# Routing rounds: first round ahead of the loop, later rounds seek each threshold from its last value in two passes

**Profile.** The page is one execution under the profiler, slowest core; times in us unless marked ns, Lnnn a source line. Parts: engine busy times, 40 slices in busy tenths (PEclk is TensorE's granted clock), DMA queues, the critical chain, the costliest instruction groups (busy, mean ns, idle before and its releaser), DMA issues.

```text
span 879.4 us, 15628 instructions
## 1 busy us (share of the span) xinstructions
PE 808.9 (92%) x5680; PEld 782.7 (89%) x5680; DVE 517.8 (59%) x1088; ACT 450.0 (51%) x810; POOL 96.1 (11%) x115
## 2 busy tenths in 40 slices
PE   5999999655669999999999999999999999999995
PEld 4887878555559999999999999999999999999994
DVE  6999999678732662564266256426625633661662
ACT  2454555344552872494287259428625832862542
POOL 1211112000030012010100201110020110001001
PEclk9999999777769999999999999999999999999998
DMA  8987878940046271433317134341713534170000
GB/s 212 260 224 194 214 208 289 200 99 0 0 102 170 72 144 54 144 74 81 128 60 143 54 143 80 81 139 41 143 54 143 93 77 156 22 135 28 1 1 27
DMA packets 27798, 98.64 MB, mean 112 GB/s; under 512 B 4400, under 2 KB 7472, under 8 KB 25840
## 3 DMA queue, kind: packets, MB, share of 16 engines
q0 software_dynamic: 8480, 40.90, 22.1%
q1 hardware_dynamic: 12656, 46.75, 17.0%
q10 hardware_dynamic: 6624, 10.49, 4.7%
HBM read 88.68 MB, written 9.44 MB: 112 GB/s over the span
## 4 chain that ended last, share of the span: by engine, by line
PE 77%; DVE 16%; issue 4%; POOL 1%; DMA 1%; DVEq 1%; ACT 0%; SPq 0%; ACTq 0%; POOLq 0%
PE ps L1244 23%; PE ps L1245 23%; PE ps L1246 23%; DVE after L842 2%; DVE kt L857 2%; DVE junk L972 1%; DVE b L848 1%; DVE at L882 1%; PE ps L1194 1%; DVE qt L856 1%; PE ps L1144 1%; PE ps L1184 1%; PE ps L1116 1%; PE ps L1239 1%; PE ps L1110 1%
## 5 line engine op out<-in xcount | busy, mean ns | idle before, releaser
L1244 PE MATMUL ps<-m_hi,w_hi 128*128 128x384 f32 x384 | 130.8, 341 | 0.2 <-DVE m_lo L1065 0.2
L1246 PE MATMUL ps<-w_hi,h_lo 128*128 128x384 f32 x384 | 129.7, 338 | 0.0
L1245 PE MATMUL ps<-w_lo,h_hi 128*128 128x384 f32 x384 | 129.3, 337 | 0.0
L1245 PE MATMUL ps<-m_lo,w_hi 128*128 128x384 f32 x384 | 129.1, 336 | 0.0
L1246 PE MATMUL ps<-m_hi,w_lo 128*128 128x384 f32 x384 | 129.0, 336 | 0.0
L1244 PE MATMUL ps<-w_hi,h_hi 128*128 128x384 f32 x384 | 128.8, 336 | 0.0
L1052 DVE SCALAR_TENSOR_TENSOR h_lo<-ps,h_hi 128x384 fp32r<-128x384 f32 x64 | 35.7, 558 | 153.7 <-ACT h_hi L723 153.7
L723 ACT ACTIVATE h_hi<-ps 128x384 fp32r<-128x384 f32 x64 | 31.5, 492 | 147.3 <-PE ps L1246 147.3
L1072 DVE TENSOR_TENSOR h_lo<-turn,h_hi 128x384 fp32r<-128x384 f32 x128 | 71.0, 554 | 57.6 <-ACT h_hi L746 57.6
L756 ACT ACTIVATE turn<-ps,quarter 128x384 f32<-128x384 f32 x128 | 73.8, 577 | 46.2 <-PE ps L1246 46.1
L750 ACT ACTIVATE turn<-turn 128x384 f32<-128x384 f32 x128 | 67.6, 528 | 42.5 <-DVE turn L1082 42.5
(11 more groups left out here) (193 smaller groups left out, 1550.1 us busy)
## 6 DMA issues: line engine op xcount, KB each, us to landing
w_lo<-in_w_dram POOLq DMA_DIRECT2D x16, 1536.0 KB, 11.1
w_raw<-in_w_dram SPq DMA_DIRECT2D x14, 1536.0 KB, 6.4
zqk<-in_zqk_dram SPq DMA_DIRECT2D x42, 192.0 KB, 3.6
w_raw<-in_wfirst_dram SPq DMA_DIRECT2D x24, 256.0 KB, 3.9
w_lo<-in_wfirst_dram POOLq DMA_DIRECT2D x2, 3072.0 KB, 18.4
vin<-in_vpad_dram ACTq DMA_DIRECT2D x22, 256.0 KB, 4.0
x_rows<-y ACTq DMA_DIRECT2D x24, 192.0 KB, 3.4
zqk<-in_zqk_dram SPq DMA_DIRECT2D x42, 96.0 KB, 3.6
```

The costliest lines, as they stand in the source:

```text
L1244: nc.tensor.matmul(out, w[0], x[0], start=first, stop=False)
L1245: nc.tensor.matmul(out, w[0], x[1], start=False, stop=False)
L1246: return nc.tensor.matmul(out, w[1], x[0], start=False, stop=last)
```

**Timings so far.**

| | before |
|---|---|
| median of 3 runs | 881.41 us (881.19 to 881.93) |
| the profiled execution: its own time | 881.14 us |
| its span | 879.4 us |
| PE busy | 808.9 us (92%) |
| DVE busy | 517.8 us (59%) |
| ACT busy | 450.0 us (51%) |
| POOL busy | 96.1 us (11%) |
| mean granted TensorE clock | 0.963 |

**Computes.**

```python
cap = N // E                      # 3072 // 8 = 384
logits = x @ w_gate               # 3072 x 8
order = np.argsort(-logits.flatten())
for idx in order:
    tok, e = (int(idx) // E, int(idx) % E)
    if assigned[tok] >= 0 or counts[e] >= cap:
        continue
    assigned[tok] = e
    counts[e] += 1
# then, for each expert e: h = relu(x[mask] @ w1[e]); out[mask] = h @ w2[e]
# then: h = x @ w_in; g = h * cos(h); g @ w_out
```

**Modification.** The first round, still with three coarse passes, stands ahead of the loop (kind 2). The coarse loop's rounds (`next_round`, `next_search`, `next_counts`) have two passes instead of three. They start from the threshold that the expert has: the first pass tries the distances 0, 2^-16, 2^-15 and so on up to 2^-2 above it, the second tries sixteenths of the interval that the first found. The threshold is kept for the next round in `theta`, not below -0.125; an expert that is not full gets 0.5 subtracted from its threshold. Fine rounds are as before. New constants are computed by VectorE after the first `prepare`. `turn_v` now waits for `floored_set` in the loop.

```diff
+    NEXT_PASSES = 2
+    UNIT = 2.0 ** -16
+    FLOOR = GRID / 2 - 0.125
+    NOT_FULL = 0.5
...
-            eng.reg_mov(r, 1)
+            eng.reg_mov(r, 2)
...
+            def start_next(spread_sem, own, r):
+                act.wait_ge(spread_sem, own)
+                nc.scalar.activation(floored[:], theta_ps, ACT.Relu, bias=floor_at[:, 0:1], scale=1.0).then_inc(floored_set, 1)
+                act.wait_ge(floored_set, r)
+                nc.scalar.activation(theta[:, 0:1], floored[:], ACT.Identity, bias=floor_at[:, 2:3], scale=1.0).then_inc(theta_set, 1)
+                nc.scalar.activation(next_thr0[:], floored[:], ACT.Identity, bias=floor_at[:, 1:2], scale=1.0).then_inc(theta_set, 1)
...
+            counts(2, COARSE)(1, 1)
+            rounds(act, (next_counts, counts(1, PASSES)))
...
+            def next_constants():
+                then(nc.vector.tensor_single_scalar(power_i[:], lev_i[:], 127 - 2 - 16, ALU.add))
+                then(nc.vector.tensor_single_scalar(power_i[:], power_i[:], 23, ALU.logical_shift_left))
+                then(nc.vector.tensor_copy(power[:], power_i[:].bitcast(F32)))
+                for l in range(2):
+                    then(nc.vector.tensor_single_scalar(is_lev[:, l:l + 1], levf[:], float(l), ALU.is_equal))
...
+                then(nc.vector.tensor_scalar(spread[:], lev_row[:], step_at[:, 1:2], step_at[:, 0:1], ALU.mult, ALU.add))
+                then(nc.vector.tensor_tensor(group_next[:, 0, :], spread[:], group[:], ALU.mult))
+                then(nc.vector.tensor_scalar(spread[:], lev_row[:], 1.0, step_at[:, 1:2], ALU.min, ALU.mult))
+                then(nc.vector.tensor_tensor(group_next[:, 1, :], spread[:], group[:], ALU.mult))
+                then(nc.vector.tensor_scalar(starts_of[:], group[:], is_lev[:, 0:1], None, ALU.mult))
+                then(nc.vector.tensor_scalar(theta[:, 1:2], is_lev[:, 0:1], NOT_FULL, None, ALU.mult))
...
+                if kind == 2:
+                    dve.wait_ge(bit_set[kind], passes)
+                    nc.vector.tensor_scalar(weighed[:], bit[:], width[-1], None, ALU.mult).then_inc(weighed_set[kind], 1)
                 dve.wait_ge(theta_spread[kind], own)
...
+            def next_round(r, own):
+                dve.wait_ge(v_turned, r)
+                dve.wait_ge(theta_set, 2 * own)
+                for k in range(NEXT_PASSES):
+                    cur = next_thr[:, 0:1] if k else next_thr0[:]
+                    if k:
+                        dve.wait_ge(thr_set[0], own)
+                    nc.vector.tensor_scalar(junk[:, 0, :], vt[0], cur, HALF / 2.0 - CAP, ALU.is_ge, ALU.add,
+                                            accum_out=cnt[:]).then_inc(dve_counted[0], 1)
+                    dve.wait_ge(dve_counted[0], own * NEXT_PASSES - (NEXT_PASSES - 1 - k))
+                    dve.wait_ge(act_counted[0], own * NEXT_PASSES - (NEXT_PASSES - 1 - k))
+                    nc.vector.scalar_tensor_tensor(bit[:], sgn[:], 0.5, cnt[:], ALU.mult, ALU.is_le).then_inc(bit_set[0], 1)
+                    if k == 0:
+                        dve.wait_ge(n_summed[0], own)
+                        nc.vector.tensor_tensor(next_thr[:], next_ps, theta[:], ALU.add).then_inc(thr_set[0], 1)
+                dve.wait_ge(bit_set[0], own * NEXT_PASSES)
+                nc.vector.tensor_tensor(weighed[:], bit[:], next_thr[:, 1:2], ALU.mult).then_inc(weighed_set[0], 1)
+                dve.wait_ge(theta_spread[0], own)
...
+            next_constants()
+            a_round(2, COARSE, 1, 1)
+            reject(1)
...
-            def turn_v(r):
-
+            def turn_v(r, loops=True):
+                if loops:
+                    pe.wait_ge(floored_set, r - 1)
                 warm(WARM_ROUND)
...
+            def spread_next(lowest_thr, bits_weighed, own, signal, first):
+                nc.tensor.matmul(theta_ps, starts_of[:], lowest_thr, start=first, stop=False, skip_group_check=True)
+                pe.wait_ge(bits_weighed, own)
+                nc.tensor.matmul(th_ps, weighed[:].to_broadcast([P, P]), group[:].rearrange("p (e l) -> p e l", l=LEVELS)[:, :, 0],
+                                 start=False, stop=True, skip_group_check=True)
+                nc.tensor.matmul(theta_ps, group[:], weighed[:], start=False, stop=True, skip_group_check=True).then_inc(signal, 1)
+
+            def next_search(r, own):
+                pe.wait_ge(bit_set[0], own * NEXT_PASSES - (NEXT_PASSES - 1))
+                for i in range(2):
+                    m = nc.tensor.matmul(next_ps[:, i:i + 1], group_next[:, i, :], bit[:], start=True, stop=True)
+                m.then_inc(n_summed[0], 1)
+                warm(WARM_COUNT)
+                pe.wait_ge(thr_set[0], own)
+                nc.tensor.matmul(th_ps, next_thr[:, 0:1].to_broadcast([P, P]), esel[:], start=True, stop=False, skip_group_check=True)
+                nc.tensor.matmul(th_ps, onerow[:], not_full[:], start=False, stop=False, skip_group_check=True)
+                nc.tensor.matmul(theta_ps, onerow[:], not_full[0:1, 0:1], start=True, stop=False, skip_group_check=True)
+                spread_next(next_thr[:, 0:1], weighed_set[0], own, theta_spread[0], False)
+                turn_v(r + 1)
...
+            turn_v(1, False)
+            pe.wait_ge(next_consts, 3)
+            searches(2, COARSE)(1, 1)
+            rounds(pe, (next_search, searches(1, PASSES)))
```

More of the change, by code:

```diff
@@ L109, in build @@
         group_first = sb("group_first", [P, P], BF16, where=att)
+        group_next = sb("group_next", [P, 2, P], BF16, where=att)
+        starts_of = sb("starts_of", [P, P], where=att)
+        lev_row = sb("lev_row", [P, P], where=att)
+        spread = sb("spread", [P, P], where=att)
+        power_i = sb("power_i", [P, 1], I32, where=att)
+        power = sb("power", [P, 1], where=att)
+        is_lev = sb("is_lev", [P, 2], where=att)
+        step_at = sb("step_at", [P, 2], where=att)
+        floor_at = sb("floor_at", [P, 3], where=att)
+        not_full = sb("not_full", [1, E], where=att)
+        next_thr0 = sb("next_thr0", [P, 1], where=att)
+        floored = sb("floored", [P, 1], where=att)
+        theta = sb("theta", [P, 2], where=att)
+        next_thr = sb("next_thr", [P, 2], where=att)
+        weighed = sb("weighed", [P, 1], BF16, where=att)
         last_step = sb("last_step", [P, 2, E], BF16, where=att)
@@ L226, in build @@
         n_ps = small[:, 0:1]
+        next_ps = small[:, 0:2]
         th_ps = small[:, 8:8 + E]
@@ L233, in build @@
         warm_ps = ps[:, 7, 256:256 + P]
+        theta_ps = ps[:, 7, 128:129]
         acc = [ps[:, i, 0:CAP] for i in range(3)]
@@ L297, in build @@
         go_on_set = sem("go_on_set")
[L298 to L305, removed]
+        thr_set = [sem("next_thr_set"), sem("fine_thr_set"), sem("first_thr_set")]
+        act_counted = [sem("next_act_counted"), sem("fine_act_counted"), sem("first_act_counted")]
+        dve_counted = [sem("next_dve_counted"), sem("fine_dve_counted"), sem("first_dve_counted")]
+        bit_set = [sem("next_bit_set"), sem("fine_bit_set"), sem("first_bit_set")]
+        weighed_set = [sem("next_weighed_set"), None, sem("first_weighed_set")]
+        n_summed = [sem("next_n_summed"), sem("fine_n_summed"), sem("first_n_summed")]
+        base_set = [None, sem("fine_base_set"), sem("first_base_set")]
+        theta_spread = [sem("next_theta_spread"), sem("fine_theta_spread"), sem("first_theta_spread")]
+        vec_round = [sem("next_vec_step"), sem("fine_vec_step")]
+        next_consts = sem("next_consts")
+        floored_set = sem("floored_set")
+        theta_set = sem("theta_set")
         tie_set = sem("tie_set")
@@ L550, in route_constants @@
                 nc.gpsimd.iota(irow[:], pattern=[[1, P]], base=0, channel_multiplier=0, allow_small_or_imprecise_dtypes=True)
+                nc.gpsimd.iota(lev_row[:], pattern=[[0, E], [1, LEVELS]], base=0, channel_multiplier=0, allow_small_or_imprecise_dtypes=True)
                 nc.gpsimd.iota(tile_no[:], pattern=[[1, NT]], base=0, channel_multiplier=0, allow_small_or_imprecise_dtypes=True)
@@ L699, in body, with next_counts @@
                                              accum_out=sgn[:]).then_inc(act_counted[kind], 1)
+                    if kind == 2:
+                        act.wait_ge(next_consts, 3)
+                        start_next(theta_spread[2], 1, 1)
                     expand(r + 1)
                 return body
+            def start_next(spread_sem, own, r):
[4 more added lines that the diff above has]
+                nc.scalar.activation(next_thr0[:], floored[:], ACT.Identity, bias=floor_at[:, 1:2], scale=1.0).then_inc(theta_set, 1)
+            def next_counts(r, own):
+                act.wait_ge(v_turned, r)
+                act.wait_ge(theta_set, 2 * own)
+                for k in range(NEXT_PASSES):
+                    if k:
+                        act.wait_ge(thr_set[0], own)
```

(69 more changed lines are left out.)

**Forecast.** Routing between the last attention batch and the experts was taken as serial, its savings reaching the end one for one. 7.65 - 1.2 - 0.4 - 1.9 - 0.9 = 3.2 us saved gave 878.2 us, range 876.0 to 891.5 us.

**Effect.** About level: a run takes 0.42% less time than it did.

The changed kernel takes 877.74 us (median of 5 runs, 876.30 to 878.22) against 881.28 us for the kernel before beside it (880.54 to 881.93). The ratio is 0.9958, 95% interval 0.9945 to 0.9971: 3.5 us or 0.4% faster. On another occasion it took 876.95 us against 881.52 us, ratio 0.9952 (0.9936 to 0.9969).

A forecast was written before the change was run, and what follows sets the result against it.

The forecast's parts named there:

- three of them lose a counting pass: Routing rounds: four rounds stay and three drop one pass of 2.55 us each, saving 7.65 us.
- The overhead: Routing stage: costs set against the dropped passes, 1.2 us in the loop, 0.4 first round, 1.9 constants, 0.9 loop entry.
- Constants: VectorE before the first count: about twenty short operations, estimated 4.5 us, partly in its waits; about 1.9 us exposed.
- Entering the loop after round one: Between round one and the loop: the loop entry, hidden until now, becomes visible and costs 0.9 us.
- Weighing the last bits and the further products: Each round, ahead of the signal: weighing bits and a further product cost 0.4 us, 1.2 us in the loop.
- The risk of a fifth round: Routing: coarser thresholds leave surplus tokens rejected a round later; a fifth round costs about 12.2 us; four chances in ten.
- the forecast of the other side: Whole kernel, if a fifth routing round becomes necessary: about 890.4 us; four chances in ten.

**Why the prediction was right, and where its terms were not.**

The main cause of the outcome is as predicted: the data still need four routing rounds, and three of them lose a counting pass. With three passes put back in the loop's rounds and all else kept, the kernel took 885.21 us against 880.75 us before (ratio 1.0044); with two passes it takes 877.74 us against 881.28 us (ratio 0.9958). The difference of the ratios, 0.0086, is 7.6 us. The prediction had 7.65 us, from a pass of 2.55 us.

The overhead was predicted as 4.4 us (1.2 us in the loop and 0.4 us in the first round for weighing the bits and a further product, 1.9 us for the constants, 0.9 us for entering the loop). The kernel with all of the change but the dropped passes measures it as about 3.9 us. The sum, 878.2 us, came near the 877.74 us measured, but its parts were not those, and the nearness is luck: costs that were put too high made up for one that was not named.

- Constants: 1.9 us predicted, 1.49 us in the trace (surplus to first count 5.18 us against 3.69 us). The reading was right: some twenty short operations on VectorE filled its wait and ran over it. No run without them was made, so the term rests on the trace.
- Entering the loop after round one: 0.9 us predicted, nothing measured. From the surplus to the next first count it takes 1.92 us, before 1.99 us, and VectorE's idle time in it ends with TensorE's last transpose, so whatever the entry takes is hidden behind that. With three-pass rounds in the loop the same stretch took 2.33 us, with 0.27 us of idle time right before the count that the profile puts down to no wait. This step of the prediction failed: it took a time that was hidden in one place to be exposed in the other without asking what ended the wait there.
- Weighing the last bits and the further products: 0.4 us a round predicted. Round 1 pays 0.51 us from its first count to the rejection (8.13 against 7.62 us). Rounds 2 and 3 pay nothing: their search takes 5.03 us against 7.61 us, 2.58 us less, a whole pass.
- What the prediction did not name: TensorE's clock. In rounds 2 to 4 of the profiled execution the change saved 4.6 us in place of three times 2.58, 7.7 us. The 3.1 us between them are 0.87 us in round 2 and 1.30 us in round 3 behind the search, where transposes ran at 1.2 GHz, and 0.95 us in the search of round 4 (5.98 us), where the fillers and the products for the next start value did. The eight first transposes behind a round take 1.1 us at 2.4 GHz and 1.97 us at 1.2 GHz; three of four groups ran at the lower clock, one of four before.

Two kernels that differ from the changed one only in fillers and one wait of TensorE show that the fillers set a time of their own. Without the wait for ScalarE, with the same six fillers behind each round, the kernel took 880.66 us (ratio 0.9999), and the idle time before the transposes grew from 0.36 to 0.88 us. With two more fillers there it took 875.73 us (ratio 0.9940). Six more fillers in each first count, with the wait left in, gave 875.40 us (ratio 0.9931).

The Trainium skill, "TensorE: Matmul & The Clock Gate", section "HAM oscillation — how this bites in real kernels", states for matmuls between waits for DMA that such a wait brings the clock down and the next stretch starts cold. The trace agrees in part, with waits for other engines: behind three of four rounds the transposes start at half clock (1.96 and 1.97 us), behind one at full clock (1.10 us).

The risk of a fifth round was real. With steps of an eighth of the interval in place of a sixteenth, five rounds were run and the kernel took 889.18 us (ratio 1.0085), slower than before. Had the sixteenths been too coarse, the forecast of the other side, 890.4 us, would have been near. The four chances in ten that the prediction gave it had no number behind them, and one outcome does not tell whether they were too many; that four rounds are enough was assumed and not worked out.

What stays open: what exactly brings the clock back. More filler helped where a break was closed with it, and also elsewhere with the breaks left in; single rounds ran at full clock behind a break of 0.88 us and at half clock with none; and two traces of the same kernel differ in the round that escapes. Which of the new parts of a round (the wait, the weighing, the extra products, the shorter search) shifts the clock most in the changed kernel was not separated.

**What to carry to other kernels.**

In a serial stage the number of passes is worth its full length, and a search that starts from the last answer needs fewer; but its resolution decides the number of rounds, and one round more (11 us here) costs more than all dropped passes bring (7.6 us). Where TensorE's short work stands on the chain between waits of other engines, look at the granted clock of that stretch: a wait taken away can make the kernel slower when the fillers behind it are not made longer (880.66 us against 877.74 us), and two more fillers a round then brought 5.2 us, more than the 3.5 us of the whole change.

**What the runs showed of the hardware.**

- Taking a wait away from TensorE cost 3.6 us: (0.9999 - 0.9958) x 881. The filler, fixed in number, ended earlier and left a break of 0.88 us before the transposes in place of 0.36 us. The first eight transposes took the same in sum over four rounds (7.00 us), the 16 behind them 11.29 us in place of 8.58 us.
- Two filler products more for each of four turns gave back 5.2 us; at half clock such a product costs about 0.49 us (2.93 us for six).
- The clock did not fall in 1.36 us of idle time behind the fillers of the kernel before: the transposes that followed took 1.09 us, and the granted clock in 205 to 207 us was 1.00.
